# Turning the tokens of the second channel mix on TensorE instead of with VectorE's block transposes and DMA

## The diff under test

The block transposes, the block moves and their semaphores go. GpSimd still copies the three tiles, now as tokens by features, and TensorE transposes them with `turn` into three PSUM banks behind steps 9, 11 and 13 of the chunk before: four transposes of 128x128 a tile. ScalarE and VectorE make `ut_h` and `ut_l` from those banks. `result` and `u_tile` keep their sizes.

```diff
-        u_tile = sb("u_tile", [P, KT, C2], c=second)
+        u_tile = sb("u_tile", [P, T2, D], c=second)
...
-        h_bank, o_bank = bank[0:2], bank[2:5]
+        h_bank, o_bank, t_bank = bank[0:2], bank[2:5], bank[5:8]
...
-            def move_blocks(c):
-
-                wait(sp, blocks_done, c * T2)
-                tokens = u_blocks.rearrange("p k (t b i) -> p k t b i", t=T2, b=NBLOCK)
-                features = u_tile[:, :, :].rearrange("p k (t a i) -> p k t a i", t=T2, a=NBLOCK)
-                for a in range(NBLOCK):
-                    for b in range(NBLOCK):
-                        sp.dma_start(features[BLOCK * b:BLOCK * b + BLOCK, :, :, a, :],
-                                     tokens[BLOCK * a:BLOCK * a + BLOCK, :, :, b, :]).then_inc(u_moved, 16)
...
-                wait(pool, utl_done, c * T2)
-                pool.tensor_copy(u_tile[:, :, t * P:t * P + P], xcols(c * C2 + t * P, P))\
+                wait(pool, t_mm, c * T2 - T2 + t + 1)
+                pool.tensor_copy(u_tile[:, t, :].rearrange("p (a b) -> p a b", a=KT), xcols(c * C2 + t * P, P))\
                     .then_inc(tile_done, 1)
...
             def high_u(c):
                 start = isinstance(c, int) and c == 0
-                if not start:
-                    wait(act, h_mm, c * M2)
-                    wait(act, u_moved, c * NBLOCK * NBLOCK * 16)
                 for t in range(T2):
-                    if start:
-                        wait(act, t_mm, t + 1)
-                    tokens = slice(t * P, t * P + P)
-                    act.activation(ut_h[:, :, tokens], first_t_bank[t][:, :].rearrange("p (a b) -> p a b", a=KT) if start else u_tile[:, :, tokens],
+                    wait(act, t_mm, c * T2 + t + 1)
+                    if t == 0 and not start:
+                        wait(act, h_mm, c * M2)
+                    act.activation(ut_h[:, :, t * P:t * P + P], (first_t_bank if start else t_bank)[t][:, :].rearrange("p (a b) -> p a b", a=KT),
                                    ACT.Copy).then_inc(uth_done, 1)
...
-            def turn_blocks(c, t):
-
-                wait(dve, tile_done, (c - 1) * T2 + t + 1)
-                wait(dve, out_done, (c - 1) * T2 * 16)
-                tokens = slice(t * P, t * P + P)
-                dve.transpose(u_blocks[:, :, tokens], u_tile[:, :, tokens]).then_inc(blocks_done, 1)
...
-                    if m in (7, 8, 9) and not last:
-                        turn_blocks(c + 1, m - 7)
                 if not last:
                     low_u(c + 1)
-                    wait(dve, u_moved, (c + 1) * NBLOCK * NBLOCK * 16)
...
+            def turn(c, t):
+
+                start = isinstance(c, int) and c == 0
+                dst = (first_t_bank if start else t_bank)[t]
+                if start:
...
                 else:
-                    wait(pe, unit_out, NC1 * NUNIT)
+                    wait(pe, tile_done, (c - 1) * T2 + t + 1)
+                    wait(pe, utl_done, (c - 1) * T2 + t + 1)
                 for n in range(KT):
-                    ins = pe.transpose(first_t_bank[t][:, n * P:n * P + P], x[:, n, t * P:t * P + P], ident[:, :])
+                    ins = pe.transpose(dst[:, n * P:n * P + P],
+                                       x[:, n, t * P:t * P + P] if start else u_tile[:, t, n * P:n * P + P], ident[:, :])
                 ins.then_inc(t_mm, 1)
...
                     if m >= 2:
                         down(c, m - 2, weights)
+                    if m in (9, 11, 13) and not last:
+                        turn(c + 1, (m - 9) // 2)
```

More of the change, by code:

```diff
@@ L64 @@
 BLOCK = 32
-NBLOCK = P // BLOCK
 def nth(k, p):
@@ L288, in build @@
         result = sb("result", [P, T2, D], c=second)
-        u_tile = sb("u_tile", [P, KT, C2], c=second)
-        u_blocks = result[:, :, :].rearrange("p t d -> p (t d)").rearrange("p (k n) -> p k n", k=KT)
+        u_tile = sb("u_tile", [P, T2, D], c=second)
         mix2_weights(2)
@@ L359, in build @@
         tile_done = sem("tile_done")
-        blocks_done = sem("blocks_done")
-        u_moved = sem("u_moved")
         t_mm = sem("t_mm")
@@ L582, in _ @@
                 load_piece(n)
-            def move_blocks(c):
-                wait(sp, blocks_done, c * T2)
-                tokens = u_blocks.rearrange("p k (t b i) -> p k t b i", t=T2, b=NBLOCK)
-                features = u_tile[:, :, :].rearrange("p k (t a i) -> p k t a i", t=T2, a=NBLOCK)
-                for a in range(NBLOCK):
-                    for b in range(NBLOCK):
-                        sp.dma_start(features[BLOCK * b:BLOCK * b + BLOCK, :, :, a, :],
-                                     tokens[BLOCK * a:BLOCK * a + BLOCK, :, :, b, :]).then_inc(u_moved, 16)
-            def results(c):
+            with sp.Fori(0, NC2) as c:
                 for t in range(T2):
@@ L597, in results @@
                     sp.dma_start(out[bass.ds(c * C2 + t * P, P), :], result[:, t, :]).then_inc(out_done, 16)
[L599 to L602, removed]
             wait(sp, out_done, NC2 * T2 * 16)
@@ L1142, in low_u @@
             def low_u(c):
-                start = isinstance(c, int) and c == 0
+                banks = first_t_bank if isinstance(c, int) and c == 0 else t_bank
                 for t in range(T2):
                     wait(dve, uth_done, c * T2 + t + 1)
-                    tokens = slice(t * P, t * P + P)
-                    dve.tensor_tensor(ut_l[:, :, tokens], first_t_bank[t][:, :].rearrange("p (a b) -> p a b", a=KT) if start else u_tile[:, :, tokens],
-                                      ut_h[:, :, tokens].bitcast(F32), ALU.subtract).then_inc(utl_done, 1)
-            def turn_blocks(c, t):
-                wait(dve, tile_done, (c - 1) * T2 + t + 1)
-                wait(dve, out_done, (c - 1) * T2 * 16)
-                tokens = slice(t * P, t * P + P)
-                dve.transpose(u_blocks[:, :, tokens], u_tile[:, :, tokens]).then_inc(blocks_done, 1)
+                    dve.tensor_tensor(ut_l[:, :, t * P:t * P + P], banks[t][:, :].rearrange("p (a b) -> p a b", a=KT),
+                                      ut_h[:, :, t * P:t * P + P].bitcast(F32), ALU.subtract).then_inc(utl_done, 1)
             def chunk(c):
@@ L1342, in other_work @@
                         mix_step(*step)
[L1344 to L1350, removed]
-                else:
-                    wait(pe, unit_out, NC1 * NUNIT)
+            def turn(c, t):
+                start = isinstance(c, int) and c == 0
+                dst = (first_t_bank if start else t_bank)[t]
+                if start:
+                    if t == 0:
+                        pe.wait_ge(u_done, T2)
+                        wait(pe, unit_out, NC1 * NUNIT - 1)
+                    elif t == 1:
+                        pe.wait_ge(gl_done, B - 1)
+                    else:
+                        wait(pe, unit_out, NC1 * NUNIT)
+                else:
+                    wait(pe, tile_done, (c - 1) * T2 + t + 1)
+                    wait(pe, utl_done, (c - 1) * T2 + t + 1)
                 for n in range(KT):
-                    ins = pe.transpose(first_t_bank[t][:, n * P:n * P + P], x[:, n, t * P:t * P + P], ident[:, :])
+                    ins = pe.transpose(dst[:, n * P:n * P + P],
+                                       x[:, n, t * P:t * P + P] if start else u_tile[:, t, n * P:n * P + P], ident[:, :])
                 ins.then_inc(t_mm, 1)
@@ L1400, in chunk @@
                         for t in range(T2):
-                            turn(t)
+                            turn(0, t)
                     if c == 0 or n == NUNIT - 1:
```

## What the kernel has to compute

```python
def _moe2_ref(x, U, V, w_ch1, w_ch2):      # x: (4, 576, 512), w_ch1: (512, 2048), w_ch2: (2048, 512)
    xt = x.transpose(0, 2, 1)
    h = xt @ U @ V
    u = x + h.transpose(0, 2, 1)
    ch = np.maximum(u @ w_ch1, 0.0) @ w_ch2
    return (u + ch)
```

## Where the time went without the edit

| what | value |
| --- | --- |
| time, median of 3 | 763.25 us (762.07 to 764.05) |
| the profiled execution | 762.07 us, span 760.0 us |
| PE, busy over the span | 739.1 us (97%) |
| DVE | 329.0 us (43%) |
| ACT | 301.3 us (40%) |
| POOL | 166.2 us (22%) |
| share of the chain that ended last, PE | 94% |
| block moves `u_tile<-result` | 80 DMAs of 48 KB, 2.0 us to landing |
| block transposes on DVE | 15, 702 ns each |
| granted TensorE clock in the last stage | 1.00 |

### Profiler output for the unedited kernel

One profiled execution on the slowest core, in us unless ns is written; L12 is line 12 of the kernel. 1 busy time (PEld: TensorE's weight loads), 2 busy tenths in 40 slices (PEclk: granted clock), 3 DMA queues, 4 the chain that ended last, 5 costly groups with the idle time before them and its releaser, 6 DMA issues.

```text
span 760.0 us, 13291 instructions
## 1 busy us (share of the span) xinstructions
PE 739.1 (97%) x4960; PEld 647.2 (85%) x4960; DVE 329.0 (43%) x695; ACT 301.3 (40%) x801; POOL 166.2 (22%) x257
## 2 busy tenths in 40 slices
PE   4799999999999999999999999999999999999998
PEld 3678888888888887888899989999999999899997
DVE  6888685868576746635321221312131131213111
ACT  4786767777777656635331111211111111112110
POOL 6897021202121133405871000000000000000000
PEclk9999999999999999999999999999999999999999
DMA  7864443333232101002342102100110210011001
GB/s 143 192 169 87 82 84 55 65 66 59 46 66 51 42 1 56 1 28 74 133 135 34 42 1 41 42 0 16 26 41 0 41 41 0 13 28 41 1 1 41
DMA packets 153746, 39.68 MB, mean 52 GB/s; under 512 B 141536, under 2 KB 147680, under 8 KB 153696
## 3 DMA queue, kind: packets, MB, share of 16 engines
q1 hardware_dynamic: 144000, 37.96, 21.5%
q10 hardware_dynamic: 9696, 1.05, 1.0%
HBM read 30.33 MB, written 4.72 MB: 46 GB/s over the span
## 4 chain that ended last, share of the span: by engine, by line
PE 94%; DVE 2%; ACT 1%; DMA 1%; issue 1%; POOL 0%; ACTq 0%; DVEq 0%
PE bank L1279 29%; PE bank L1281 28%; PE bank L1280 28%; PE bank L1331 3%; PE bank L1300 2%; PE bank L1320 2%; PE bank L1423 1%; PE bank L1435 1%; PE bank L1313 1%; POOL w_l L647 0%; ACTq L916 0%; DMA stage<-in_moe_w_ch_dram 0%; ACT probs L766 0%; DVE probs L1052 0%; DVE q_t L1030 0%
## 5 line engine op out<-in xcount | busy, mean ns | idle before, releaser
L1246 DVE SCALAR_TENSOR_TENSOR h_l<-bank,h_h 128x384 fp32r<-128x384 f32 x96 | 53.5, 558 | 288.1 <-ACT h_h L991 288.1
L991 ACT ACTIVATE h_h<-bank 128x384 fp32r<-128x384 f32 x96 | 47.1, 491 | 312.1 <-PE bank L1281 312.1
L1281 PE MATMUL bank<-ut_h,w_l 128*128 128x384 f32 x384 | 129.4, 337 | 0.0
L1279 PE MATMUL bank<-ut_h,w_h 128*128 128x384 f32 x384 | 129.3, 337 | 0.0
L1280 PE MATMUL bank<-ut_l,w_h 128*128 128x384 f32 x384 | 128.9, 336 | 0.0
L1281 PE MATMUL bank<-w_h,h_l 128*128 128x512 f32 x288 | 113.7, 395 | 0.0
L1280 PE MATMUL bank<-w_l,h_h 128*128 128x512 f32 x288 | 113.5, 394 | 0.0
L1279 PE MATMUL bank<-w_h,h_h 128*128 128x512 f32 x288 | 112.0, 389 | 0.0
L1279 PE MATMUL bank<-xs_h,wk_h 128*128 128x256 f32 x288 | 84.9, 295 | 0.2
L1280 PE MATMUL bank<-xs_l,wk_h 128*128 128x256 f32 x288 | 81.1, 282 | 0.0
L1281 PE MATMUL bank<-xs_h,wk_l 128*128 128x256 f32 x288 | 80.9, 281 | 0.0
(11 more groups left out here) (120 smaller groups left out, 1183.9 us busy)
## 6 DMA issues: line engine op xcount, KB each, us to landing
stage<-in_moe_w_ch_dram SPq DMA_DIRECT2D x16, 512.0 KB, 3.3
out_dram<-result SPq DMA_DIRECT2D x18, 256.0 KB, 2.0
u_tile<-result SPq DMA_DIRECT2D x80, 48.0 KB, 2.0
q_raw<-in_q_dram SPq DMA_DIRECT2D x64, 40.0 KB, 2.1
q_raw<-in_q_dram SPq DMA_DIRECT2D x64, 32.0 KB, 2.0
v_raw<-in_v_dram SPq DMA_DIRECT2D x32, 64.0 KB, 2.4
k_raw<-in_k_dram SPq DMA_DIRECT2D x48, 40.0 KB, 2.1
k_raw<-in_k_dram SPq DMA_DIRECT2D x52, 32.0 KB, 2.0
```

Source lines behind the costliest of these rows:

```text
L991: act.activation(h_h[:, m % KRING, :], h_bank[m % 2][:, 0:C2], ACT.Relu).then_inc(hh_done, 1)
L1246: dve.scalar_tensor_tensor(h_l[:, m % KRING, :], h_bank[m % 2][:, 0:C2], 0.0, h_h[:, m % KRING, :].bitcast(F32), op0=ALU.max, op1=ALU.subt ...
L1279: pe.matmul(dst, lhs[0], rhs[0], start=start, stop=False)
L1281: return pe.matmul(dst, lhs[1], rhs[0], start=False, stop=stop)
```

## Expected

The prediction took TensorE to bound the second channel mix: 763.25 us plus 15 groups of four transposes at 0.49 us, 7.4 us, summed to 770.6 us. It forecast 770.4 us, range 767.8 to 773.0 us.

## Measured

New time over old: 1.0090, so slower.

| | before | after |
| --- | --- | --- |
| time, median | 763.25 us (762.07 to 766.25, 7 runs) | 770.03 us (768.83 to 773.17, 7 runs) |
| ratio, 95% interval | | 1.0090 (1.0067 to 1.0112) |
| the profiled execution | 762.07 us, span 760.0 us | 768.66 us, span 766.9 us |
| PE busy | 739.1 us | 745.8 us |
| DVE busy | 329.0 us | 319.4 us |

A forecast was written before the change was run, and what follows sets the result against it.

The forecast's parts named there:

- The sum behind the forecast: Whole kernel: 763.25 us before plus 7.4 us for 15 groups of transposes on TensorE gives 770.6 us.
- TensorE bounds the stage: Second channel mix: TensorE is busy for the whole of every 4 us window, while VectorE is mostly waiting.
- The removed block moves and block transposes cost TensorE nothing: Second channel mix: 22 matmuls per 4 us window with DMA engines 0.46 or 0.01 busy, so removal gives nothing back.
- The way named for the other side: Second channel mix: removed SBUF traffic cost TensorE 1.6 us a chunk, giving 762.6 us; no separate chance given.
- No new wait: Second channel mix: transposes wait only for things long done, and the 3.0 us margin at a chunk's border stays.
- The price of a transpose: TensorE, second channel mix: four at 0.103 us plus 0.08 us make 0.49 us a group, 7.4 us for 15.
- the fear of 0.15 us more for every switch to and from the transposes: TensorE, second channel mix: a switch paid 15 times, at 0.15 us more each, gives 772.9 us; no separate chance given.

## Looking back

### Why the prediction was right

The measured time, 770.03 us (ratio 1.0090, 1.0067 to 1.0112), is near the forecast: 770.4 us, slower. The sum behind the forecast gave 770.6 us; no reason was given for the 0.2 us between them, and they are smaller than the scatter of the runs. The main cause, outright: the change moves work from engines that had time to spare onto TensorE, which has none in the second channel mix. It adds 60 transposes of 128x128 there at 0.11 us each, 6.6 us, and the whole stage grew by 6.4 us. With the transposes alone added to the kernel before, their results unread and all of the old block moves kept, the kernel took 770.01 us, ratio 1.0090 (1.0066 to 1.0113).

**TensorE bounds the stage.** Right. Before the change it was busy through every 4 us window of the stage that was looked at, and 94% of the chain that ended last was TensorE's. After it, VectorE had 9.6 us less to do and the core 32000 DMA packets fewer, and none of that came off the time. The Trainium skill ("VectorE: DVE Perf Modes", Rules for kernel authors) says to transpose 128x128 on TensorE if a destination in PSUM will do, and with the DMA crossbar otherwise. That looks at the transpose alone, and the time here went against it: the choice hung on which engine set the end. The route through VectorE and plain DMAs, with block transposes of 0.70 us a tile of 128x512 and 2.0 us for a block move to land, was free, and the 0.44 us a tile on TensorE were paid in full.

**The removed block moves and block transposes cost TensorE nothing.** Right. The rows behind it, matmuls counted in windows of 4 us, could not have shown a loss of 1.6 us in a chunk of 67 us, as the prediction said itself; a run of its own did. Without them and with nothing in their place, the kernel took 762.72 us against 763.39 us before, ratio 0.9997 (0.9982 to 1.0013), and a chunk of 384 tokens took 66.86 us against 66.85 us. The way named for the other side, that SBUF traffic had been slowing TensorE by 1.6 us a chunk, is ruled out by this.

**No new wait.** Right. The matmul in front of a group of transposes was followed at the usual distance of 0.24 us, and at the first chunk's border the low halves were ready 3.1 us before the next chunk's first matmul (3.0 us before the change; the prediction took the next chunk's first matmul for the first reader of the low halves, which is the one behind it, so the real margin is 0.2 us more in both kernels). The kernel with unread transposes has none of the new dependences and is as slow as the change.

**The price of a transpose.** Right in that TensorE pays for each, a little too high in the size. The sum took 1.23 us for twelve transposes as 0.103 us each, and added 0.08 us, by which the matmul behind them was longer, to every group of four: 0.49 us a group, 7.4 us in all. A group costs 0.44 us and all of them 6.6 us. The 0.08 us is not paid per group. It belongs to the transposes: (1.23 + 0.08) / 12 = 0.11 us each. Two runs show it. With every group made twice, the time was 775.87 us (ratio 1.0159, 1.0135 to 1.0183) and a chunk was longer by 1.35 us for twelve transposes more, 0.11 us each. With the same 60 transposes put one by one into 60 places, the time was 771.08 us (ratio 1.0087, 1.0061 to 1.0114) and a chunk took 68.08 us against 68.12 us in groups of four: four times as many entries into the stream, at no price. That also answers the fear of 0.15 us more for every switch to and from the transposes.

**What stays open.** The same twelve transposes made a chunk longer by 1.36 us where the block moves were kept, by 1.27 us with the change and by 1.23 us one at a time, that is 0.10 to 0.11 us each, while at the transposes themselves the starts give 0.11 us in all three. The difference, at most 0.13 us a chunk, lies in the ordinary matmuls between them and was not traced to anything. Nor do the runs show why a transpose takes 0.11 us.

### What to carry to other kernels

Before moving work to the engine that is best at it, ask which engine sets the end of that stage. Work on an engine with time to spare can be free however clumsy it looks, if its result is there in time and it takes nothing from the bounding engine; remove it alone to see whether it is. Work added to the bounding engine was paid in full here. Price a row of instructions in a pipelined stream by starts: take the distance from the start of the first to the start of the second matmul behind the row, subtract the distance from start to start that one such matmul has elsewhere, and divide the rest by the number of instructions. Split a price into a part per piece and a part per group only when a run has changed one of the two numbers.

### What the runs showed of the hardware that was not expected

An fp32 transpose of 128x128 put alone between matmuls of fp32r costs as much as one in a row, 0.11 us, though the recorded length of each is 0.27 us. Changing over from matmuls to a transpose and back 60 times instead of 15 did not lengthen a chunk: its step was 68.08 us against 68.12 us, and steps of kernels with the same twelve transposes differ by up to 0.13 us. The Trainium skill ("TensorE: Matmul & The Clock Gate", Part 4: PE-mode transpose) has about 275 ns for a 128x128 bf16 transpose within a kernel. The recorded length here, of fp32, is 272 ns, but what the stream pays is 0.11 us. With 120 of them between the matmuls the granted clock stayed at 1.00 from 350 us to the end.
